# A fourth weight unit and three zero blocks loaded later, and the last pair's memory norms computed ahead of its mixing

### Which function is being tuned?

```python
local = softmax(causal(q @ k.T / sqrt(D))) @ v
q_p = elu(q) + 1
mem_out = (q_p @ M_prev) / ((q_p * z_prev).sum(-1) + 1e-6)
x = g * mem_out + (1 - g) * local            # g = sigmoid(beta) per head
x = x as (2304, 512)

logits = x @ w_gate;  e_idx = argmax(logits)
gate_w = softmax(logits)[e_idx];  eom = sigmoid(x @ w_output_gate)
for e in range(8):
    rows = (e_idx == e)
    out[rows] = gate_w * eom[:, e] * (relu(x[rows] @ w1[e]) @ w2[e])

h = out @ w_in
result = (h - tanh(h)) @ w_out
```

### What does the change do?

Six things are done. (1) On the sync queue the load of weight unit 3 moves from ahead of the last scatters to behind the load of slot 1's rows; the block of zeros that this queue wrote before slot 1's rows goes behind them too. (2) On ScalarE's queue the two early blocks of zeros go behind the landing of slot 1's rows, and weight unit 4 is loaded after unit 3 has been converted and not before it. (3) For the last pair TensorE computes the memory products and norms of all five tiles first, then turns slot 0's rows, then the averages; VectorE inverts the five norms in one instruction, and five multiplications follow. (4) TensorE's two address loads for the first slot move to the start of the program. (5) VectorE splits slot 0's hidden rows before it finishes the row table (`r_slots`), and GpSimd no longer waits for that table ahead of three pieces of unit 1's low part. (6) The count of the last batch comes after two of the four column parts of the first product and not after one.

```diff
@@ sync queue @@
             load_unit(sp, 2, expert_of(sp, 2))
-            sp.wait_ge(x_ok, NP * QT)
-            load_unit(sp, 3, expert_of(sp, 3))
             even = [expert_of(sp, 2 * j) for j in range(0, E, 2)]
             sp.wait_ge(r_fill, 1)
             sp.dma_start(xs[bass.ds(row, P), :], zeros[:, :]).then_inc(first_filled, 16)
-            fill(sp, even[1])
+            third = expert_of(sp, 3)
+            sp.wait_ge(first_filled, 16)
             sp.wait_ge(scattered, 16 * TILES)
-            sp.wait_ge(first_filled, 16)
             sp.dma_start(xin[:, 1, :], xs[bass.ds(second, P), :]).then_inc(xin_ok[1], 16)
-            for e in even[2:]:
+            for e in even[1:]:
                 fill(sp, e)
+            sp.wait_ge(x_ok, NP * QT)
+            load_unit(sp, 3, third)
             sp.wait_ge(zero_out, 16 * (SLOTS - N // P + 1))
             sp.wait_ge(filled, 16 * (E - 1))
             sp.wait_ge(r_slots, 1)
@@ GpSimd @@
-            pool.wait_ge(r_slots, 1)
             for q in LOW_POOL:
@@ ScalarE @@
             act.wait_ge(r_fill, 1)
-            for e in odd[:2]:
-                fill(act, e)
             act.wait_ge(x_ok, NP * QT)
             act.wait_ge(scattered, 16 * TILES)
-            for e in odd[2:]:
+            act.wait_ge(xin_ok[1], 16)
+            for e in odd:
                 fill(act, e)
+            convert(3)
             load_unit(act, 4, expert_of(act, 4))
-            convert(3)
             convert(4)
@@ VectorE @@
+            def last_mixes():
+                n, p = NP - 1, (NP - 1) % 2
+                for i in range(QT):
+                    dve.wait_ge(norm_pe, i + 1)
+                    dve.scalar_tensor_tensor(wts[:, p, i, 2:4], mix4(n, i)[:, 2:4, D], 1e-6, inv_g[:, n % PAIRS, :], ALU.add, ALU.mult
+                                             ).then_inc(wts_step, 1)
+                dve.wait_ge(wts_step, 2 * n * QT + QT)
+                dve.reciprocal(wts[:, p, :, 2:4], wts[:, p, :, 2:4]).then_inc(wts_step, QT)
+                ...
+                for i in range(QT):
+                    ...
+                    dve.tensor_tensor(mixed[0:R, t % 2, :, :], mix4(n, i)[0:R, :, 0:D], wts[0:R, p, i, :, None].to_broadcast([R, 4, D]),
+                                      ALU.mult).then_inc(mixed_dve, 1)
...
+            last_mixes()
             split_x(0)
...
             relu_half(0, 1)
+            for j in range(2):
+                hid_high(0, j)
+                hid_low(0, j)
             rs(dve.tensor_reduce(row0, started2[:, :, :], AX.X, ALU.add))
             ...
             dve.tensor_tensor(table[:, 2, :], row0, spare, ALU.subtract).then_inc(r_slots, 1)
-            for j in range(2):
-                hid_high(0, j)
-                hid_low(0, j)
@@ TensorE @@
             pe.wait_ge(c_pool, 2)
+            up_at = pe.value_load(...)
+            down_at = pe.value_load(...)
...
+            def last_backs():
+                n, p = NP - 1, (NP - 1) % 2
+                ...
+                for i in range(QT):
+                    if i >= 2:
+                        pe.wait_ge(mixed_dve, (n - 1) * QT + i + 1)
+                    mm(mix_ps(n, i)[:, 2 * (D + 1):4 * (D + 1)], phi[:, p, i * P:(i + 1) * P],
+                       mz_sb[:, p, :, :].rearrange("p h d -> p (h d)"), start=True, stop=True).then_inc(norm_pe, 1)
+                turn_in(0, 0)
+                for i in range(QT):
+                    if i == 1:
+                        pe.wait_ge(av_moved, NP)
+                    pe.wait_ge(wts_step, 2 * n * QT + i + 1)
+                    pe.transpose(mix4(n, i)[:, 0:2, 0:D], ot_sb[:, i * P:(i + 1) * P], ident[:, :]).then_inc(mixed_pe, 1)
...
             logit(B - 1, QT - 1, t_ps[1], (QT - 1) * 2 * E).then_inc(logit_ok, 1)
-            up_at = pe.value_load(...)
-            down_at = pe.value_load(...)
...
-            up_part(up_at, 0, 0)
+            for c in range(2):
+                up_part(up_at, 0, c)
             count(B - 1, t_ps[0], 0, QT + 1)
-            for c in range(1, CD):
+            for c in range(2, CD):
                 last = up_part(up_at, 0, c)
```

More of the change, by code:

```diff
@@ L258, in mix_ps @@
         def mix_ps(n, i):
+            if n == NP - 1 and i == 1:
+                return t_ps[1]
             if n >= NP - 2:
@@ L285, in build @@
         part_done, part_ok = sem("part_done"), sem("part_ok")
+        norm_pe = sem("norm_pe")
         scattered, filled, first_filled = sem("scattered"), sem("filled"), sem("first_filled")
@@ L1022, in mix @@
                                   ALU.mult).then_inc(mixed_dve, 1)
+            def last_mixes():
[6 more added lines that the diff above has]
+                dve.reciprocal(wts[:, p, :, 2:4], wts[:, p, :, 2:4]).then_inc(wts_step, QT)
+                dve.wait_ge(wts_step, 2 * NP * QT)
+                dve.wait_ge(wts_l, 3 * NP)
+                for i in range(QT):
+                    t, R = n * QT + i, rows(i)
+                    dve.wait_ge(mixed_pe, t + 1)
+                    dve.wait_ge(x_ok, t - 1)
+                    dve.tensor_tensor(mixed[0:R, t % 2, :, :], mix4(n, i)[0:R, :, 0:D], wts[0:R, p, i, :, None].to_broadcast([R, 4, D]),
+                                      ALU.mult).then_inc(mixed_dve, 1)
             def phis(n):
@@ L1133, in _ @@
                         order()
-                    if i == 0 and n >= 2 and n != NP:
+                    if i == 0 and 2 <= n < NP:
                         mix(n - 2, QT - 1)
@@ L1137, in _ @@
                         move_first(n - 1)
-                    if i == 3 and 1 <= n <= NP:
+                    if i == 3 and 1 <= n < NP:
                         mix(n - 1, 0)
-                    if i == 4 and 1 <= n <= NP and n != NP - 1:
+                    if i == 4 and 1 <= n < NP - 1:
                         mix(n - 1, 2)
@@ L1151, in _ @@
                         mix(n - 1, 2)
-                    if i == 4 and 1 <= n <= NP:
+                    if i == 4 and 1 <= n < NP:
                         mix(n - 1, 3)
@@ L1371, in _ @@
             pe.wait_ge(c_pool, 2)
+            up_at = pe.value_load(slot_i[0:1, ring_at(0):ring_at(0) + 1], min_val=0, max_val=RING - 1)
+            down_at = pe.value_load(slot_i[0:1, ring_at(1):ring_at(1) + 1], min_val=0, max_val=RING - 1)
             pe.wait_ge(c_dve, 1)
@@ L1524, in back @@
                         pe.wait_ge(mixed_dve, t - 1)
-                    if i >= 2 and n == NP - 1:
-                        pe.wait_ge(mixed_dve, t - QT + 1)
                 mm(mix_ps(n, i)[:, 2 * (D + 1):4 * (D + 1)], phi[:, p, i * P:(i + 1) * P],
@@ L1535, in turn_in @@
                 last.then_inc(x_turned, 1)
+            def last_backs():
+                n, p = NP - 1, (NP - 1) % 2
+                pe.wait_ge(phi_ok, NP)
+                pe.wait_ge(first_moved, NP)
+                pe.wait_ge(moved_b, NP * QT)
+                for i in range(QT):
[9 more added lines that the diff above has]
+                    pe.transpose(mix4(n, i)[:, 0:2, 0:D], ot_sb[:, i * P:(i + 1) * P], ident[:, :]).then_inc(mixed_pe, 1)
             score(0)
@@ L1551, in _ @@
                         parts_of(b, half, s_ps[m % 2][1])
-                    if i == 0 and n >= 2:
+                    if i == 0 and 2 <= n <= NP:
                         back(n - 2, QT - 1)
@@ L1564, in _ @@
                         if i == 2 and n == NP:
-                            turn_in(0, 0)
+                            last_backs()
                     if routed and half in ROUTE and i == 2:
@@ L1580, in _ @@
                                 pe.wait_ge(r_ranks, b + 1)
-                            back(n - 1, 0)
-                        if i == 4:
+                            if n < NP:
+                                back(n - 1, 0)
+                        if i == 4 and n < NP:
                             back(n - 1, 2)
@@ L1585, in _ @@
                         turn(m)
-                    if 1 <= n <= NP:
+                    if 1 <= n < NP:
                         if i == 3:
@@ L1613, in _ @@
             logit(B - 1, QT - 1, t_ps[1], (QT - 1) * 2 * E).then_inc(logit_ok, 1)
-            up_at = pe.value_load(slot_i[0:1, ring_at(0):ring_at(0) + 1], min_val=0, max_val=RING - 1)
-            down_at = pe.value_load(slot_i[0:1, ring_at(1):ring_at(1) + 1], min_val=0, max_val=RING - 1)
             def up_part(r, j, c):
```

### What does the profiler show before the change?

How to read it: one execution, slowest core, us unless ns; L and a number is a source line. 1 busy time by engine, 2 the same in 40 slices (tenths; PEclk the granted TensorE clock), 3 DMA queues, 4 the chain that set the end, 5 groups by cost and what they waited for, 6 DMA issues and landing times.

```text
span 983.0 us, 16863 instructions
## 1 busy us (share of the span) xinstructions
PE 958.6 (98%) x5460; PEld 804.9 (82%) x5461; DVE 653.8 (67%) x1259; ACT 515.2 (52%) x1077; POOL 448.0 (46%) x318
## 2 busy tenths in 40 slices
PE   7999999999999999999999999999999999999998
PEld 4777777776678888888888788999999999999997
DVE  4787878878656444444444477777777777777664
ACT  5999898887314311013120365555565655555653
POOL 3565675767685973036452464322322322322222
PEclk9999999999999999999999999999999999999999
DMA  9555574843857643135641110010100100100000
GB/s 215 146 159 149 148 200 117 232 162 106 322 198 254 216 172 130 43 128 213 255 172 46 61 44 1 5 61 1 33 33 1 43 23 1 65 1 1 33 1 32
DMA packets 51015, 103.73 MB, mean 106 GB/s; under 512 B 7424, under 2 KB 16640, under 8 KB 50432
## 3 DMA queue, kind: packets, MB, share of 16 engines
q1 hardware_dynamic: 35216, 58.06, 20.1%
q10 hardware_dynamic: 12816, 35.33, 10.0%
q0 software_dynamic: 2912, 9.44, 2.9%
HBM read 82.62 MB, written 20.19 MB: 105 GB/s over the span
## 4 chain that ended last, share of the span: by engine, by line
PE 86%; DVE 6%; DMA 2%; ACT 2%; issue 2%; POOL 1%; SPq 1%; ACTq 0%; DVEq 0%; POOLq 0%
PE scores L1723 6%; PE scores L1725 6%; PE scores L1724 6%; PE average L1630 5%; PE average L1632 4%; PE average L1631 4%; PE scores L1619 4%; PE scores L1621 4%; PE scores L1620 4%; PE average L1500 4%; PE average L1740 2%; PE mix L1741 2%; PE turned L1740 2%; PE average L1741 2%; PE turned L1741 2%; PE mix L1740 2%
## 5 line engine op out<-in xcount | busy, mean ns | idle before, releaser
L654 POOL TENSOR_TENSOR g_lo<-g,g_hi 128x384 fp32r<-128x384 f32 x96 | 98.0, 1021 | 274.9 <-ACT g_hi L895 274.4
L617 POOL TENSOR_TENSOR ring<-ring 128x2048 fp32r<-128x2048 f32 x28 | 128.3, 4621 | 93.2 <-ACT ring L824 77.2
L824 ACT ACTIVATE ring<-ring 128x2048 fp32r<-128x2048 f32 x28 | 52.2, 1909 | 175.2 <-PE average L1632 75.6
L885 ACT ACTIVATE sq<-scores 128x384 f32<-128x384 f32 x96 | 47.2, 491 | 164.4 <-PE scores L1725 164.4
L1723 PE MATMUL scores<-yt_hi,w_in_hi 128*128 128x384 f32 x384 | 131.2, 342 | 1.7 <-DVE yt_lo L1340 1.7
L1725 PE MATMUL scores<-yt_hi,w_in_lo 128*128 128x384 f32 x384 | 129.6, 337 | 0.0
L1724 PE MATMUL scores<-yt_lo,w_in_hi 128*128 128x384 f32 x384 | 129.0, 336 | 0.0
L1332 DVE COPY_PREDICATED ser<-big,th 128x384 f32<-128x384 int32 x96 | 119.1, 1240 | 3.3
L1327 DVE TENSOR_TENSOR ser<-ser,sq 128x384 f32<-128x384 f32 x96 | 55.9, 582 | 96.0 <-ACT ser L888 96.0
L1619 PE MATMUL scores<-ring,xt_hi 128*128 x200 | 81.3, 406 | 2.5 <-issue 1.5
L1630 PE MATMUL average<-ring,hidt_hi 128*128 x200 | 80.6, 403 | 1.0 <-DVE hidt_lo L1197 1.0
(11 more groups left out here) (300 smaller groups left out, 2467.5 us busy)
## 6 DMA issues: line engine op xcount, KB each, us to landing
ring<-in_w ACTq DMA_DIRECT2D x12, 2048.0 KB, 8.9
q_sb<-in_qt SPq DMA_DIRECT2D x46, 288.0 KB, 4.3
k_sb<-in_kt SPq DMA_DIRECT2D x32, 288.0 KB, 4.4
xin<-x_sorted SPq DMA_DIRECT2D x27, 256.0 KB, 2.7
y_sorted<-y_sb SPq DMA_DIRECT2D x25, 256.0 KB, 2.4
v_sb<-in_v SPq DMA_DIRECT2D x16, 256.0 KB, 2.8
ring<-in_w SPq DMA_DIRECT2D x8, 512.0 KB, 5.2
ring<-in_w SPq DMA_DIRECT2D x2, 2048.0 KB, 11.2
```

The costliest lines, as they stand in the source:

```text
L617: pool.tensor_tensor(ring[:, ring_at(k), 1, part], ring[:, ring_at(k), 1, part].bitcast(F32), ring[:, ring_at(k), 0, part].bitcast(F32), A ...
L654: pool.tensor_tensor(g_lo[:, t % GRING, :], g32[:, t % 2, :], g_hi[:, t % GRING, :].bitcast(F32), ALU.subtract).then_inc(g_lo_ok, 1)
```

### How long did it take before?

| | |
|---|---|
| time, median of 3 (lowest to highest) | 984.52 us (984.32 to 985.14) |
| the profiled execution: its own time / its span | 984.8 us / 983.0 us |
| TensorE matmul busy | 958.6 us (98%) |
| VectorE / ScalarE / GpSimd busy | 67% / 52% / 46% |
| share of the chain that ended last: PE, DVE, DMA, ACT, issue | 86%, 6%, 2%, 2%, 2% |
| weight unit, issue to landing, sync queue / ScalarE queue | 11.2 us / 8.9 us (medians) |
| block of slot rows `xin`, issue to landing | 2.7 us (median) |

### What was expected?

TensorE was taken to bound the kernel, busy without a gap after about 277 us. Of its lead of about 3 us only 1.1 us should reach the end: 984.5 - 1.1 = 983.4 us, range 981.0 to 986.0.

### What happened to the run time?

About level: a run takes 0.27% more time than it did.

The changed kernel took 988.32 us (median of 8 executions, 987.65 to 989.51), the kernel before 985.20 us (8 executions of the same series). The ratio is 1.0027, with a 95% interval of 1.0016 to 1.0038: slower. The profiled execution took 988.74 us with a span of 986.9 us, 3.9 us more than the span of before.

What follows compares the result with a forecast made beforehand.

Steps and rivals of the forecast that it cites:

- TensorE's lead: Between attention and slot 2: TensorE reaches the turning of slot 1's rows about 3 us sooner, at 262.5 us.
- The address loads: Ahead of TensorE's first product: 1.5 us of issue goes away with the early address loads.
- scatters 0.7 us earlier: Ahead of slot 1's read: scatters some 0.7 us earlier help bring that read to about 259.6 us.
- No gain from the norms: Last pair's norms: nothing expected; VectorE saves some 1.5 us, but TensorE's transposes come later.
- The wait for slot 2's rows: Before slot 2's turning: this wait grows, so only 1.1 us of TensorE's lead reaches the end.
- the second gate: Slot 2's rows, behind all zero blocks and unit 3: some 4 MB from 260 us, turned at about 273.6, against 274.67.
- The other side: Sync queue: unit 3 takes 11 us, slot 2's rows land behind it at about 277, time 987.0 us; slower had 0.16.
- The later units 3 and 4 have slack: Weight loads: units 3 and 4, loaded later, have slack; no size given.

### Why was the prediction wrong?

**The outcome and its main cause.** The forecast was 983.4 us and most likely no change; the kernel became 3.1 us slower. The rows of slot 2 may be read only when all blocks of zeros have landed. The change put seven of them, instead of four, behind the read of slot 1's rows, and the 2 MB of unit 3 beside them. They had all landed only at about 275.7 us, and TensorE stood still for 7.6 us. With nothing undone but the place of unit 3, loaded behind that read, the read came at 269.1 instead of 275.7 us, and the kernel took 984.7 us, 0.9997 of the kernel before. With unit 3 left there and two of the zero blocks put back ahead of slot 1's rows, the read came at 271.2 us and the kernel took 984.9 us, ratio 1.0000. So neither the late blocks nor the unit beside them is a loss alone; together they are. The loss needs nothing of the compute side: the new order of the queues alone, in the kernel before, gave a ratio of 1.0041.

**TensorE's lead: right.** The forecast had TensorE about 3 us earlier at slot 1's rows, and these read at 259.6 us and turned at 262.5 us. They were read at 259.96 and turned at 262.79 us, and in a repeat at 258.84 and 261.48 us. The address loads (1.5 us of issue) are gone. Its term of scatters 0.7 us earlier came out in the repeat (the last at 256.04 instead of 256.76 us) but not in the first profile (257.17 us).

**No gain from the norms: right in the trace, not settled by the time.** The last tokens' turning waits 0.8 us instead of 0.4 us for GpSimd's sums. With the norms moved alone, slot 1's rows were read 0.7 us earlier but turned 1.1 us later, and slot 3's turned 0.4 us earlier. The ratio was 0.9987 (0.9977 to 0.9998), which these steps do not explain.

**The wait for slot 2's rows: the step that failed.** The forecast called it the second gate. It took some 4 MB from 260 us on, ten microseconds for their transfer and four for latencies and issues, and had slot 2's rows turned at 273.6 us. They were turned at 278.6 us, so that 18.6 us and not 13.6 were needed. The mechanism was named, and the term was too small. From the first of these blocks' issue (261.2) to the last landing (275.7) it took 14.5 us, and the row read and its landing another 2.8 us. The transfer was not even: from 260 to 265 us the DMA engines were busy 0.58 of the time and moved 209 GB/s, from 265 to 270 us they were busy 0.93 and moved 228 GB/s, from 270 to 275 us they moved 396 GB/s. The forecast reckoned near the higher rate throughout. The forecast also did not see how late the last block is issued: four blocks on ScalarE's queue wait for slot 1's landing and go out from 263.5 to 268.1 us. Those issued after unit 3 took over 7 us each, so the last one, issued at 267.8 us, landed at about 275.

**The other side, half right.** The forecast's way to a slower kernel was 987.0 us, through slot 2's rows landing behind unit 3 in the same queue. That is not what happened, though the time is near: the read was not issued before 275.74 us and took 2.8 us. Unit 3 did take the 11 us or so that this forecast gave it (11.6 us). But it was the zero blocks beside it that were slow. The four on ScalarE's queue took 7.1 us (median) from issue to landing with unit 3 on the other queue, and 2.1 us without it. The Trainium skill, on the page "DMA: Bandwidth & Descriptors", section "Queues, rings and completion order", says that each DMA engine takes turns between the queues that have work, packet by packet; the 7.1 and 2.1 us agree with that. The same section says that a completion signal lands only after every earlier write of that DMA engine, also of its other queues. No run here tells these two apart.

**What the forecast had left out.** After the long wait TensorE ran at the lower clock for a while: from slot 2's turning to slot 3's took 8.87 us in one profile of the changed kernel and 9.66 us in the other, instead of 7.96 us, so that 0.9 and 1.7 us were lost. With idle products through the wait it took 7.93 us, at the full clock. The ratio was then 1.0015 (1.0006 to 1.0024), whose interval overlaps that of the change.

**"The later units 3 and 4 have slack": true here, false for any gain.** In the changed kernel no product waits for a weight unit, since TensorE is late itself. As soon as the rows come in time, the weights are the next limit. With unit 3 loaded behind the read of slot 2's rows slot 3 was 2.8 us ahead, and slot 6 lost 1.9 us in a wait for GpSimd's low part of unit 6. With both units there, on ScalarE's queue, and four zero blocks early, slot 3 was 3.2 us ahead and 3.2 us were lost in two such waits, ratio 1.0000. GpSimd begins units 5 and 6 after a step of VectorE's. With unit 3 late it began them at 307.3 us, against 306.7 us before: the low parts come when they did, and the lead runs into them.

**A better version.** With all eight zero blocks issued as soon as their rows are known, unit 3 behind slot 2's rows, and unit 4 ahead of the conversion of unit 3, the kernel took 984.73 us against 986.11 us, ratio 0.9986 (0.9976 to 0.9996). In its profile the span is 2.5 us shorter, with slot 3's rows turned 1.9 us earlier (280.74 against 282.63); 0.9 us of the 2.5 are slots of 12.25 instead of 12.29 us, which are not shown to belong to the edit. The norms moved alone had nearly the same ratio in the same series (0.9987), so the time does not show that the order of the queues is what wins. TensorE still waits there 3.3 us for slot 1's rows, whose read is at 262.0 us, against 258.8 to 260.0 us with the changed kernel's queues.

### What carries over to other kernels?

When transfers are moved behind a gate, add up what now stands between that gate and the next one, by bytes and by the last issue, not by the mean: here 4 MB and a last issue at 268 us moved the next gate by 6 us. Bulk loads with slack belong behind the small transfers that the busiest engine needs next; another queue for them was not shown to help, since small reads beside them took 6.1 and 8.4 us there as well. But the lead that this gives must be matched by the next chain, here the weights' low parts, or it turns into another wait. A few blocks can be nearly free where all of them are not: from the issue of the first zero block to slot 1's read it took 7.3 us with only that one early, 7.7 us with three, 8.2 to 8.7 us with four and 10.4 us with eight.

### What was not expected of the hardware?

A block of 256 KB on one queue took 2.1 us from issue to landing (median of four) without a weight unit beside it and 7.1 us with a 2 MB load on another queue. A read of 256 KB took 2.7 us with no load issued before it, 7.6 us right behind one 2 MB load on its own queue, and 12.0 us behind such a load with a second one following on the other queue. With both loads on the other queue a read took 8.4 us, with one there 6.1 us; issued some 2 us before a load on its own queue landed, it took 2.7 us. How much of this is the queue and how much the shared engines no run separates.

A slot took 12.29 us in the kernel before and 12.25 us in both profiles of the changed kernel, with the same products. Both values occur among the experiments, six profiles of the fourteen with 12.25 us and eight with 12.29. With the queues as before the slots took 12.29 us (283.33 to 295.62) with the whole compute side changed and 12.25 us with the norms alone; with the changed queues 12.25 us, but 12.29 us with the idle products. So neither the order of the queues nor that of the products sets it. Over 22 slots it is 0.9 us, a third of the measured difference. Only the changed kernel was profiled twice, so whether the value belongs to a kernel or to an execution stays open, and so does the cause.
